# First expert chosen from two batches; slots 0 and 1 of the expert stage start before the slot table

### What does this kernel compute?

```python
def _moe_ref(x, w_gate, w1, w2) -> np.ndarray:          # x: (4608, 512), E = 8, F = 1024
    logits = x @ w_gate
    expert_idx = np.argmax(logits, axis=1)
    logits_shift = logits - logits.max(-1, keepdims=True)
    probs = np.exp(logits_shift)
    probs /= probs.sum(-1, keepdims=True) + 1e-09
    gate_w = probs[np.arange(N), expert_idx]
    out = np.zeros((N, D), dtype=np.float32)
    for e in range(E):
        mask = expert_idx == e
        if not mask.any():
            continue
        xe = x[mask]
        h = np.maximum(xe @ w1[e], 0.0)
        ye = h @ w2[e]
        out[mask] = gate_w[mask, None] * ye
    return out

def reference(...):                                     # p, q, k, v: 8 batches of 8 heads, 576 tokens, 64 wide
    p_packed = sm_attn(p, k, v)
    x = sm_attn(q, p_packed, p_packed)                  # transposed and reshaped to (4608, 512)
    x = _moe_ref(x=x, **moe_kwargs)
    return _moe2_ref(x=x, **moe2_kwargs)                # (s * relu(x @ w_in)**2 + b) @ w_out
```

### What does the change do?

The lead expert is chosen after two batches instead of one, which makes sure that it has at least 128 rows by then. Slot 0's rows are loaded once batches 0 and 1 are scattered and the unit 14 of the attention is mixed; its rows are turned before unit 15's gates, in another PSUM bank, and its up product is cut into pieces (a step of 512 columns by 128 rows each) that stand behind the last two mixings. `lead_second_row` works out slot 1's row from the final count, in four operations, and SP loads it from there; slot 1 no longer reads the table. `slot_in(1)` and `slot_in(2)` stand in the middle of the down products of slots 0 and 1; slot 1 now runs up, turn and down before slot 2 begins. On VectorE the low halves of slot 0's hidden rows and of slot 1's rows stand inside the table's chain. On ScalarE slot 0's store waits for the table, and slot 1's ReLU stands behind that store. On GpSimd batch 6's scatters no longer wait for the ranks of batch 7.

```diff
@@ -347,6 +352,14 @@
 
         a2T_flat = a2T[:].rearrange("p a t n -> p a (t n)")
 
+        def x_bank(s):
+
+            return TX0_AT if isinstance(s, int) and s == 0 else TXB
+
+        def h_bank(s, n):
+
+            return H0_AT[n] if isinstance(s, int) and s == 0 else HB + n
+
...
@@ -423,16 +436,25 @@
                     n = u - (UNITS - NCH + 2)
                     chunk(n, n, expert_chunk(lead_, n))
                 load_v(u)
-            for n in range(NCH - 2, NCH):
-                chunk(n, n, expert_chunk(lead_, n))
+            chunk(NCH - 2, NCH - 2, expert_chunk(lead_, NCH - 2))
+
+            for b in range(2):
+                sp.wait_ge(x_sent[b], BATCH_DMA)
+            sp.wait_ge(t0_full, UNITS)
+            sp.wait_ge(t1_full, UNITS)
+            sp.wait_ge(pk_full, UNITS - 1)
+            sp.dma_start(xin[:], rows_dram[bass.ds(row, P), :]).then_inc(xin_in, 16)
+            chunk(NCH - 1, NCH - 1, expert_chunk(lead_, NCH - 1))
 
             sp.wait_ge(need_done, 1)
             sent = sp.value_load(sent_need[0:1, 0:1], min_val=BATCH_DMA, max_val=2 * BATCH_DMA)
+            sp.wait_ge(tx_full, 1)
+            sp.wait_ge(gid_done, 1)
+            sp.wait_ge(next_done, 1)
+            next_row = sp.value_load(lead_next[0:1, 0:1], min_val=0, max_val=E * REG - P)
             for b in range(XBUFS):
-                sp.wait_ge(x_sent[b], 2 * BATCH_DMA if b < 2 else sent)
-            sp.wait_ge(t0_full, UNITS)
-            sp.wait_ge(t1_full, UNITS)
-            sp.dma_start(xin[:], rows_dram[bass.ds(row, P), :]).then_inc(xin_in, 16)
+                sp.wait_ge(x_sent[b], 2 * BATCH_DMA if b < 1 else sent)
+            sp.dma_start(xin[:], rows_dram[bass.ds(next_row, P), :]).then_inc(xin_in, 16)
             sp.wait_ge(wtables, 1)
             second = sp.value_load(expert_of[0:1, 1:2], min_val=0, max_val=E - 1)
             for n in range(EARLY, 2 * NCH):
@@ -560,7 +582,7 @@
                     if b + 1 < B:
                         pool.wait_ge(pk_done, u + 1)
                     scatter(b - 2, 4)
-                    if b + 1 < B:
+                    if b + 2 < B:
                         pool.wait_ge(shift_done, u + 1)
                     scatter(b - 2, 5)
                 if 3 <= b < B - 1:
@@ -573,12 +595,14 @@
                     scatter(b - 1, 0)
                     pool.wait_ge(m1_done, min(u + 3, UNITS))
                     scatter(b - 1, 1)
-                    if b >= 3:
+                    if 3 <= b < B - 2:
                         round_low(2 * b - 5)
                     scatter(b - 1, 2)
-                    pool.wait_ge(xlg_done, u + 1)
+                    if b + 2 < B:
+                        pool.wait_ge(xlg_done, u + 1)
                     scatter(b - 1, 3)
-            pool.wait_ge(pos_done, B)
+                    if b + 2 == B:
+                        round_low(2 * b - 5)
             for j in range(J):
                 scatter(B - 2, j)
             for j in range(J):
...
@@ -818,12 +842,8 @@
             with pe.Fori(2, UNITS // 2 - 1) as g:
                 for par in range(2):
                     iteration(2 * g + par, par, g - 2)
-            for it in range(UNITS - 2, UNITS + 2):
+            for it in range(UNITS - 2, UNITS):
                 iteration(it, it % 2, it // 2 - 2)
-
-            ranks(B - 1)
-            pe.wait_ge(xa_done, UNITS)
-
 
             def split_mm(dst, lhs, col, rhs, first_, last_):
 
...
                 for k_ in range(KD):
-                    last = nc.tensor.transpose(ps[:, TXB, k_ * P:(k_ + 1) * P], xin[:, k_ * P:(k_ + 1) * P], ident[:])
+                    last = nc.tensor.transpose(ps[:, x_bank(s), k_ * P:(k_ + 1) * P], xin[:, k_ * P:(k_ + 1) * P], ident[:])
                 last.then_inc(tx_full, 1)
+
+            def slot_0_up(steps):
+
+                for n, k_ in steps:
+                    rhs = [part(0, hl, k_ * FE + n * 512, 512) for hl in range(2)]
+                    last = split_mm(ps[:, h_bank(0, n), :], xT, k_ * P, rhs, k_ == 0, k_ == KD - 1)
+                    if k_ == KD - 1:
+                        last.then_inc(h_full, 1)
 
             def slot_up(s):
                 ready, buf = KD, 0
-                if not isinstance(s, int) or s > 0:
+                if not isinstance(s, int) or s > 1:
                     ready = pe.value_load(w_need[0:1, bass.ds(s, 1)], min_val=KD, max_val=E * NCH)
                     buf = pe.value_load(w_off[0:1, bass.ds(s, 1)], min_val=0, max_val=WBUF)
 
@@ -864,6 +892,8 @@
                 pe.wait_ge(hlo_done, 2 * s + 2)
                 pe.wait_ge(y_done, s + 1)
                 for k_ in range(KE):
+                    if isinstance(s, int) and s < 2 and k_ == KE // 2:
+                        slot_in(s + 1)
                     rhs = [part(buf, hl, KD * FE + k_ * DM, DM) for hl in range(2)]
                     last = split_mm(ps[:, YB, :], hT, k_ * P, rhs, k_ == 0, k_ == KE - 1)
                 last.then_inc(y_full, 1)
@@ -879,23 +909,36 @@
                     last.then_inc(th_full, 1)
 
             slot_in(0)
-            slot_up(0)
+            turn_pk(UNITS - 1, 1)
+            gate_packs(UNITS - 1, 1)
+            score_packs(UNITS - 1, 1)
+            mix_packs(UNITS - 2, 0, True)
+            pe.wait_ge(conv, KD)
+            pe.wait_ge(xlo_done, 1)
+            slot_0_up([(0, 0), (0, 1), (0, 2)])
+            ranks(B - 2)
+            mix_packs(UNITS - 1, 1, True)
+            slot_0_up([(0, 3), (1, 0), (1, 1), (1, 2), (1, 3)])
+            ranks(B - 1)
+            pe.wait_ge(xa_done, UNITS)
             pe.wait_ge(rank_read, B + 1)
             slot_turn(0)
-            slot_in(1)
             slot_down(0)
+            slot_up(1)
+            slot_turn(1)
+            slot_down(1)
             pe.wait_ge(wtables, 1)
             before3 = pe.value_load(slots_m3[0:1, 0:1], min_val=N // P - 3, max_val=SLOTS - 3)
-            slot_up(1)
-            slot_in(2)
-            slot_turn(1)
+            slot_up(2)
+            slot_in(3)
+            slot_turn(2)
             def slot_step(s):
                 slot_up(s)
                 slot_in(s + 1)
                 slot_down(s - 1)
                 slot_turn(s)
 
-            for s in range(2, N // P - 2):
+            for s in range(3, N // P - 2):
                 slot_step(s)
             with pe.Fori(N // P - 2, before3 + 2) as s:
                 slot_step(s)
@@ -1071,6 +1114,23 @@
                 act.wait_ge(exp_in, b + 1)
                 nc.scalar.activation(powers[:], shifted[:], ACT.Exp).then_inc(exp_out, 1)
 
+            def x_hi(s):
+                act.wait_ge(tx_full, s + 1)
+                nc.scalar.copy(xT[0][:], ps[:, x_bank(s), :]).then_inc(xhi_done, 1)
+
+            def relu(s, halves=(0, 1)):
+                for n in halves:
+                    act.wait_ge(h_full, 2 * s + n + 1)
+                    nc.scalar.activation(hsb[:, n * 512:(n + 1) * 512], ps[:, h_bank(s, n), :], ACT.Relu).then_inc(relu_done, 1)
+
+            def keep_columns(s, n):
+                kept = 3 * s - n if n else 0
+                for i in range(n, 0, -1):
+                    nc.scalar.copy(gid[i][:], gid[i - 1][:]).then_inc(gid_done, 1)
+                    act.wait_ge(gid_done, kept + n - i)
+                nc.scalar.copy(gid[0][:], xin[:, DM:]).then_inc(gid_done, 1)
+                act.wait_ge(gid_done, kept + n if n else 1)
+
             for g in (0, 2):
                 act.wait_ge(pt_full, g + 1)
                 nc.scalar.activation(p_columns(g), ps[:, P_AT[g], :].rearrange("p (k q) -> p k q", k=4), ACT.Copy,
@@ -1086,6 +1146,9 @@
             for it in range(UNITS + 1):
                 if it < UNITS:
                     out_q(it)
...
@@ -1110,20 +1173,12 @@
 
             exp_logits(B - 2)
             exp_logits(B - 1)
+            relu(0)
 
             def load(s):
 
...
                 row = act.value_load(y_at[0:1, bass.ds(s, 1)], min_val=0, max_val=N)
                 act.dma_start(ys_dram[bass.ds(row, P), :], ysb[:]).then_inc(y_out, 16)
 
-            def keep_columns(s, n):
-                kept = 3 * s - n if n else 0
-                for i in range(n, 0, -1):
-                    nc.scalar.copy(gid[i][:], gid[i - 1][:]).then_inc(gid_done, 1)
-                    act.wait_ge(gid_done, kept + n - i)
-                nc.scalar.copy(gid[0][:], xin[:, DM:]).then_inc(gid_done, 1)
-                act.wait_ge(gid_done, kept + n if n else 1)
-
-            x_hi(0)
-            keep_columns(0, 0)
-            act.wait_ge(need_done, 1)
-            sent = act.value_load(sent_need[0:1, 0:1], min_val=BATCH_DMA, max_val=2 * BATCH_DMA)
-            for b in range(XBUFS):
-                act.wait_ge(x_sent[b], 2 * BATCH_DMA if b < 2 else sent)
-            act.wait_ge(tables, 1)
-            before3 = act.value_load(slots_m3[0:1, 0:1], min_val=N // P - 3, max_val=SLOTS - 3)
-            load(1)
-            relu(0)
             h_hi(0)
             x_hi(1)
             keep_columns(1, 1)
```

(62 more changed lines are left out.)

### What does the profiler show before the change?

How to read it: one execution, slowest core, us unless ns; L and a number is a source line. 1 busy time by engine, 2 the same in 40 slices (tenths; PEclk the granted TensorE clock), 3 DMA queues, 4 the chain that set the end, 5 groups by cost and what they waited for, 6 DMA issues and landing times.

```text
span 1464.5 us, 27950 instructions
## 1 busy us (share of the span) xinstructions
PE 1405.3 (96%) x9900; PEld 1201.0 (82%) x9901; DVE 658.7 (45%) x1259; ACT 558.0 (38%) x1149; POOL 438.6 (30%) x335
## 2 busy tenths in 40 slices
PE   6888589999999999998999999999999999999998
PEld 5666468888888888886889999999999989899997
DVE  3788831111111111114574555646555464655644
ACT  5567123333333333334443343433334334333322
POOL 0146576959577987710001010010101001010101
PEclk9899599999999999999999999999999999999999
DMA  9699354535453553543766565655656566565651
GB/s 297 201 296 296 104 161 162 156 123 159 137 180 119 184 180 116 165 186 101 242 217 217 178 225 167 207 194 187 223 169 230 164 204 204 185 225 158 214 166 74
DMA packets 81808, 270.00 MB, mean 184 GB/s; under 512 B 9136, under 2 KB 23472, under 8 KB 71472
## 3 DMA queue, kind: packets, MB, share of 16 engines
q1 hardware_dynamic: 61904, 211.61, 45.5%
q0 software_dynamic: 7104, 33.60, 6.0%
q10 hardware_dynamic: 12704, 23.41, 5.3%
HBM read 222.64 MB, written 45.94 MB: 183 GB/s over the span
## 4 chain that ended last, share of the span: by engine, by line
PE 92%; DVE 3%; DMA 2%; issue 2%; ACT 1%; ACTq 0%; POOL 0%; SPq 0%; DVEq 0%
PE psum L830 19%; PE psum L832 19%; PE psum L831 19%; PE psum L916 8%; PE psum L918 8%; PE psum L917 8%; PE psum L878 2%; PE psum L665 2%; PE psum L839 1%; PE psum L907 1%; DMA q_sb<-in_q_dram 1%; PE psum L767 1%; PE psum L726 1%; PE psum L705 1%; PE psum L780 1%
## 5 line engine op out<-in xcount | busy, mean ns | idle before, releaser
L916 PE MATMUL psum<-y_combinations,w_in_pairs 128*128 128x256 f32 x1008 | 283.9, 282 | 2.0 <-DVE r_relu L1654 1.1
L918 PE MATMUL psum<-y_combinations,w_in_pairs 128*128 128x256 f32 x1008 | 283.4, 281 | 0.0
L917 PE MATMUL psum<-y_combinations,w_in_pairs 128*128 128x256 f32 x1008 | 283.1, 281 | 0.0
L638 POOL DMA_INDIRECT out_dram<-weights_raw,out_row_of_y x36 | 34.6, 962 | 800.6 <-ACT weights_raw L1258 792.1
L830 PE MATMUL psum<-weights_split,gT 128*128 128x512 f32 x576 | 229.2, 398 | 0.7 <-DVE gT L1668 0.7
L831 PE MATMUL psum<-weights_split,gT 128*128 128x512 f32 x576 | 226.1, 393 | 0.0
L832 PE MATMUL psum<-weights_split,gT 128*128 128x512 f32 x576 | 225.8, 392 | 0.0
L916 PEld LDWEIGHTS psum<-y_combinations,w_in_pairs 128*128 128x128 f32 x1008 | 191.1, 190 | 8.4 <-issue 1.3
L917 PEld LDWEIGHTS psum<-y_combinations,w_in_pairs 128*128 128x128 f32 x1008 | 191.2, 190 | 5.8
L918 PEld LDWEIGHTS psum<-y_combinations,w_in_pairs 128*128 128x128 f32 x1008 | 191.2, 190 | 0.0
L1509 DVE TENSOR_TENSOR hT_lo<-psum,hT_hi 128x512 fp32r<-128x512 f32 x78 | 50.2, 686 | 258.7 <-ACT hT_hi L1131 258.0
(11 more groups left out here) (230 smaller groups left out, 2161.5 us busy)
## 6 DMA issues: line engine op xcount, KB each, us to landing
w_in_pairs<-w_in_combinations SPq DMA_DIRECT2D x72, 1280.0 KB, 5.9
w_in_pairs<-w_in_combinations SPq DMA_DIRECT2D x72, 512.0 KB, 4.2
weights_raw<-in_moe_w_dram SPq DMA_DIRECT2D x64, 512.0 KB, 4.1
w_in_combinations<-w_in_combinations_sb POOLq DMA_DIRECT2D x8, 1792.0 KB, 6.8
y_sorted<-y_slot ACTq DMA_DIRECT2D x39, 256.5 KB, 3.7
x_slot<-x_by_expert ACTq DMA_DIRECT2D x38, 257.0 KB, 2.8
k_sb<-in_k_dram SPq DMA_DIRECT2D x16, 576.0 KB, 6.8
q_sb<-in_q_dram SPq DMA_DIRECT2D x16, 576.0 KB, 8.6
```

The costliest lines, as they stand in the source:

```text
L638: nc.gpsimd.indirect_dma_start(out, bass.IndirectOffsetOnAxis(ap=out_row[:, t:t + 1], axis=0), osb(i), None).then_inc(out_done, 16)
L916: nc.tensor.matmul(dst, ring[:, slot, a_, 0, k_, :], ops[:, 0, b_, k_, :], start=opens, stop=False, skip_group_check=not first_)
L917: nc.tensor.matmul(dst, ring[:, slot, a_, 0, k_, :], ops[:, 1, b_, k_, :], start=False, stop=False, skip_group_check=not first_)
L918: done_ = nc.tensor.matmul(dst, ring[:, slot, a_, 1, k_, :], ops[:, 0, b_, k_, :], start=False, stop=closes, skip_group_check=not first_)
```

### What were the times without the change?

| what | before |
|---|---|
| median of three runs | 1471.31 us (1468.21 to 1471.38) |
| the profiled execution | 1466.22 us, span 1464.5 us |
| TensorE busy | 1405.3 us (96%) |
| VectorE, ScalarE, GpSimd busy | 45%, 38%, 30% |
| TensorE busy, 0 to 150 us | 123.23 us at a granted clock of 0.92 |
| TensorE busy, 150 to 200 us | 30.15 us at a granted clock of 0.63 |
| TensorE busy, 210 to 220 us | 10.00 us at a granted clock of 1.00 |
| TensorE busy, 400 to 640 us | 240.00 us at a granted clock of 1.00 |
| start to start of two up or down matmuls | 0.43 us near 195 us, 0.23 us near 203 us |
| last operation of the slot table on VectorE | 185.39 us, 0.19 us long |
| last operation of the weight table | 191.28 us, 0.19 us long |
| last scatter issued on GpSimd | 190.57 us |

### What was predicted before the run?

TensorE never waits from about 200 us, so how early slots run back to back counts; slots 0 and 1 down and slot 2 up reached near 211.5 us, not 220.4, give about 9 us: 1462.5 us, range 1456 to 1469.

### What happened to the run time?

Change in run time: -0.69%.

| | before | after |
|---|---|---|
| median, same chip (7 runs each) | 1471.38 us (1468.21 to 1477.09) | 1464.25 us (1460.66 to 1465.77) |
| ratio after / before | | 0.9931, 95% interval 0.9914 to 0.9949 |
| the profiled execution, span | 1466.22 us, 1464.5 us | 1465.08 us, 1463.4 us |

The change makes the kernel 7.1 us faster in the medians. The two profiled executions differ by only 1.1 us, though, so the traces have to be compared piece by piece. First the timeline of TensorE after, the rows that answer to the earlier trace rows: start, length, engine, instruction, and in brackets the idle time before it and what ended that.

What follows compares the result with a forecast made beforehand.

Steps and rivals of the forecast that it cites:

- the main mechanism: Between attention and experts on TensorE: slot 0 loaded about 25 us earlier, its up product filling gaps around last mixings and ranks.
- the forecast's price: At slots 0 and 1: slot table about 3 us later, 2 to 3 us new idle time, 2 to 3 us half clock.
- Slot 0's down product 14.6 us earlier: On TensorE behind the last ranks: slot 0's down product starts near 179 us, not 193.6 us.
- The up product fills gaps and costs the ranks little: Around the last two mixings: slot 0's 8.0 us up product fills gaps; last ranks stay within 1.5 us of their old time.
- a later table: In VectorE's slot table chain: two inserted low-half operations delay the table by about 3 us.
- 2 to 3 us of new idle time: Before slot 1's down product: ReLU waits for slot table, down product for weight table and low half, near 197 us.
- more matmuls at half clock: On TensorE in the first slots: more matmuls run at the half clock, costing 2 to 3 us.
- the table that was feared: The slot table, expected about 3 us late, with slot 1's ReLU waiting for it.

### Why was the prediction right, and what it did not see?

The forecast was 1462.5 us (1456 to 1469), 9 us faster; measured were 1464.25 us, 7.1 us faster. Direction, range and the main mechanism held, but the total is closer than its terms: a gain larger than forecast stands against a loss that was not in the sum, and that they nearly cancel is luck. One of the waits in the forecast's price was put down to the wrong cause.

**The main cause.** The kernel is faster because TensorE gets work between the end of the attention and the slot table, where it used to wait. It has two parts, and the gain clear of noise came only with both. With slot 0's up product put back behind the last ranks the kernel took 1470.18 us, and with slot 1 put back behind the table 1470.34 us, against 1464.25 us with both and about 1472 us with neither. Each of those two kernels is the same as before within its interval (ratios 0.9985 and 0.9984, intervals 0.9959 to 1.0010 and 0.9953 to 1.0014), and both intervals lie above that of the change (0.9914 to 0.9949).

That does not mean that one part alone does nothing. From VectorE's last one-hot operation, behind which the ranks stand, to the turn of slot 2's hidden rows TensorE's work took:

| kernel | us |
|---|---|
| expert stage of before, four profiles (the kernel before twice, once with only the lead from two batches, once with two unused tiles) | 47.9 to 49.2 |
| changed kernel, first trace; with its tiles elsewhere | 37.0; 35.3 |
| changed kernel, slot 0's up product behind the last ranks | 42.0 |
| changed kernel, slot 1 behind the table | 44.6 |

So slot 1's lead alone shortened the stretch by 6 to 7 us and the early up product alone by 3 to 5 us, and the two roughly add up. Both one-part kernels also carry the 3.1 us loss in the dense block that is told below, which by these traces hides most of what the one part wins. A one-part kernel without that loss was not run.

**Slot 0's down product 14.6 us earlier: right.** Counted from the last ranks it starts 15.3 us earlier (5.5 us behind them, not 20.8 us), and counted from the last one-hot operation 15.1 us (6.1 us behind it, not 21.2 us). Slot 0's load was issued 0.8 us ahead of the last ranks before and 24.6 us ahead of them after, about as forecast (25 us earlier), and the two parts of the up product took 6.9 us in the gaps (3.3 and 3.6 us), not 8.0 us.

**The up product fills gaps and costs the ranks little: right in effect.** The ranks come 24.00 us behind the last unit's key scores with the up product's pieces in front of them and 23.99 us without. In two other executions with the pieces in front the ranks did start 1.8 us after the one-hot rows were ready, but VectorE's first step on them came only 0.2 us later for it. The prediction put the ranks within 1.5 us of their old clock time, near 174 us; they came at 176.9 us, because that execution's attention ran 7.5 us late. Among four executions with the same attention instructions the start of the last unit spreads over 7.8 us, so that is mostly scatter of the runs, and no absolute time in this stretch can be compared between two single traces.

**The price: a later table, 2 to 3 us of new idle time, more matmuls at half clock.** The table was done 12.8 us behind the last ranks before and 14.7 us after. This is 1.9 us, where 3 us were forecast. The new idle time ahead of slot 1's down product was 1.93 us, in size as forecast (2 to 3 us), but it did not come from the later table. The forecast had slot 1's ReLU wait for the slot table and the down product for the weight table. The ReLU of the second half, the last to come, waited for TensorE (ScalarE's timeline of the changed kernel):

```profile
196.50 0.60 ACT L1124 ACTIVATE h_relu<-psum 128x512 f32<-128x512 f32 x1 [1.43 <-PE psum L852]
```

and VectorE, with the weight table finished at 197.35 us, waited another 0.99 us for ScalarE's high half before it formed the low half that the down product needs (its timeline):

```profile
197.18 0.17 DVE L1664 TENSOR_SCALAR weight_offset<-e_i 1x43 int32<-1x43 int32 x1
198.34 1.29 DVE L1568 TENSOR_TENSOR hT_lo<-psum,hT_hi 128x512 fp32r<-128x512 f32 x2 [0.99 <-ACT hT_hi L1186]
```

The idle time is the same 1.93 us in the changed kernel with its tiles elsewhere and in the one with slot 0's up product behind the ranks: it is slot 1's own chain of ReLU, turn, high half and low half, with no other slot's work in between. Before, slot 2's up product stood there.

The 2 to 3 us forecast for more matmuls at half clock did not come. Start to start a 512-column matmul of these slots takes 0.43 us at half clock (1.2 GHz) and 0.23 us at full clock (2.4 GHz). Some 18 to 23 of them ran at half clock in the four profiles with the expert stage of before, and 22 and 17 in the two of the changed kernel. From the last ranks to the turn of slot 2 the mean granted clock was 0.82 before and 0.86 after (0.95 with the tiles elsewhere). Altogether that stretch shrank by 11.15 us, where the forecast had about 9 us.

**What the sum left out.** The prediction took everything behind slot 2 as unchanged. One thing there is not, for certain: the change's two one-element tiles push most other tiles 64 bytes further in each partition, and with those addresses the dense block takes 3.1 us more: the kernel before with the two tiles declared and unused took 1475.48 us (ratio 1.0032, interval 1.0012 to 1.0052), and the changed kernel with the tiles declared elsewhere took 1459.72 us (ratio 0.9918). One group of the dense block takes 85.75 us at the old addresses and 86.1 us at the new ones, in both pairs. What in those addresses costs the time was not tried.

Two smaller differences are open or only moved. Slot 3's rows are now turned directly ahead of the turn of slot 2, so its up product waits 0.89 us for its low half; in the kernel before a whole down product lies between. But there slot 2's up product had the same wait (0.84 us), inside the stretch that shrank, so this wait is shifted by one slot and not new. A further 1.6 us ahead of the dense block in the first pair of traces may or may not be the change's: that stretch takes 18.5 to 20.35 us in the four profiles with the expert stage of before, where two profiles of the kernel before itself differ by 1.7 us, and 19.5 to 20.95 us in the four with the changed one.

**A smaller matter.** The stretch from the last unit's key scores to the last ranks was 3.35 us shorter in the changed kernel's first trace. It can't be counted as the change's: over the eight profiles the stretch took 24.0 to 29.5 us, and 29.0 us in the changed kernel with the tiles moved, which was nonetheless the fastest. What stands behind most of it is a VectorE operation of the expert choice that stretches by 2 to 3 us beside a GpSimd subtraction. It was caught in all four profiles with the expert stage of before and in two of the four with the changed one. The change puts that subtraction behind two more scatters, so it may have a part in this; four executions are too few to tell.

### What carries over to other kernels?

Where a chain of small operations stands between two dense stages, look for work that needs less than the chain's last result (here a first slot that any two batches fill, and a second whose address needs one count), and run it ahead. Here each of the two slots shortened the stretch, but only both together showed clear of noise in the kernel's time. Count from a fixed event close to the change, and one that the change can't move itself, not from the start of the span: the attention's scatter here was as large as the gain. When forecasting a wait, follow the slot's own chain too: the table that was feared came in time, and the slot's ReLU and halves set the wait. After a change that only adds a small tile, compare stages that it does not touch; when they have moved, put the tile where it shifts nothing.

### What did the runs show of the hardware?

**Addresses.** Moving tiles by 64 bytes in each partition, with the same instructions, changed a TensorE-bound stage by 0.4% (85.75 and 86.09 us for a group), and the other way round with the changed program (86.10 and 85.76 us). In the dense block a 256-column matmul took 281 to 282 ns in the mean before and 282 to 283 ns after, while the 512-column ones took 392 to 398 ns and 391 to 397 ns. Which operand it is was not tried.

**VectorE held up by GpSimd.** In all eight profiles a small VectorE operation of the expert choice (six profiles, 2.3 to 3.0 us) or of the lead expert's count (five, 0.6 to 1.3 us) stretches until a GpSimd subtraction of 1024 columns ends. From the timelines of VectorE and GpSimd of the kernel before:

```profile
159.99 0.20 DVE logits_shifted L1329
160.19 2.90 DVE eq L1330
163.11 0.21 DVE eq L1333
```

```profile
160.66 2.35 POOL L523 TENSOR_TENSOR weights_split<-weights_raw,weights_split 128x1024 fp32r<-128x1024 f32 x1
```

(the first fence is from the chain of waits, the second from GpSimd's timeline). The operation on 96x48 elements, which takes 0.20 us elsewhere, took 2.9 us and ended within 0.1 us of the end of GpSimd's at 163.01 us. In the changed kernel's first trace the subtraction ran at 169.85 us beside other work, and no such operation of the expert choice was caught; in that with the tiles moved it caught the one-hot operation for 2.81 us. The first trace of the changed kernel shows a smaller case:

```profile
153.00 1.29 DVE L1491 TENSOR_TENSOR lead_counts<-counts_so_far,lead_onehot 1x8 f32<-1x8 f32 x1
```

```profile
151.92 2.36 POOL L545 TENSOR_TENSOR weights_split<-weights_raw,weights_split 128x1024 fp32r<-128x1024 f32 x1 [4.71 <-ACT weights_split L1111]
```

Eight elements took 1.29 us and ended when GpSimd did, at 154.28 us. The operations that were held have two inputs in SBUF. One that reads PSUM was not held: the two row products that began at 170.10 us beside GpSimd's subtraction at 169.85 us took their usual 1.81 us. The Trainium skill, "SBUF — State Buffer", section Terms, says that VectorE and GpSimd arbitrate for a shared port pair, held for the full instruction, and that the loser fully blocks; "GPSIMD Engine Reference", section 1, Specifications, names VectorE instructions with two SBUF inputs as those in contention. The traces agree that the VectorE operation is held until GpSimd's ends, 2.9 us for a 0.20 us operation. What they leave open is why it was the loser: in five of the six profiles it started 0.3 to 0.6 us ahead of GpSimd's recorded start, more than its usual length, and GpSimd's starts in a profile are rough. That moving GpSimd's subtraction would win the time was not tried.
